# Pooled attention with a Mish feed-forward: sum and reciprocal placed ahead of VectorE's copy, first low parts subtracted on GpSimd, the first feed-forward unit issued earlier

## The chip, the cores and the metric

The kernel runs on one core of one Trainium2 chip. The metric is device microseconds of one execution, as the median of several runs. The engines are called by their names in the profile: PE is TensorE (PEld its weight loads), DVE is VectorE, ACT is ScalarE, POOL is GpSimd, SP is SyncE, which only issues DMAs here.

## The reference

```python
# q, k, v: (4, 8, 1152, 64) float32; w_in (512, 2048), w_out (2048, 512)
q_pool = q.reshape(B, H, S // 2, 2, D).mean(axis=3)          # 576 pooled queries a head
scores = np.matmul(q_pool, k.transpose(0, 1, 3, 2)) / sqrt(D)
attn = softmax(scores)                                        # rows of 1152
x = np.matmul(attn, v)  ->  (2304 tokens, 512)
h = x @ w_in
y = (h * np.tanh(softplus(h))) @ w_out                        # Mish, then the projection
```

## The kernel before, in words

The kernel first does the attention, then the feed-forward part. The 32 heads are worked in 16 pairs. A pair has nine query tiles of 128 rows (`TILES`; the last one holds the 64-row rests of both heads), so there are 144 tiles, numbered `r`. All engines walk one loop of steps, and `step` s handles tile s in its first stages and older tiles in the later ones:

- PE `scores(s)`: eight matmul instructions (sixteen for the ninth tile) into the four banks `s_ps`, in two pieces j = 0 and 1. Piece j waits for the exponentials of the tile before (`exp_done`), which empty its banks.
- DVE `max_piece(s, 0)`, `(s, 1)`, then `max_tile(s)`: the negative row maximum of each piece, and the lower of both (`low`).
- ACT `exps(s, 0)`, `(s, 1)`: exp of each piece with its own maximum, and the piece sums. `shrinks(s)` computes the factors that bring both pieces to one maximum.
- POOL `weigh(r)`: a tiny product into `row_sum`. DVE `sum_tile(r)`: the sum of it (`sums`) and the reciprocal (`recip`), two steps after the maxima (`SUM_LAG = 2`). POOL `normalize(r)`: a tiny product (`factor`) and the big one over the 1152 columns of `probs`. POOL's order is `weigh(r + 1)`, `normalize(r)`, and once a pair `sum_q`, which adds neighbouring queries for the pair after the next, ahead of `weigh(r + 1)` at r % 9 == 6.
- PE `turn(s)`: transposes the tile s - 5 (`LAG = 5`) into the three banks `ring`, and in six of nine steps a third of the next pair's keys or queries with them. ACT copies the first and third bank to `pT`, DVE's `keep_turned` the second.
- PE `values(u, j)`: a part of the product with v for a unit u of four or five tiles, into `o_ps`. PE's order in a step is scores, values, turn. ACT's `keep_x` moves a finished unit to `xT`.

The steps of a pair are counted from 0 to 8. In steps 0, 6 and 8 of a pair `turn` carries no keys or queries.

The feed-forward part multiplies in parts of reduced precision: `x_hi` is x rounded to fp32r, `x_lo` the remainder, and the same for `w_in` and `w_out`. The first pieces are prepared during the attention. `W_AT` names twelve steps, every second one from 108 to 130: ACT rounds a 128x256 piece of `w_in` in it. `X_AT` names eight steps at the end of the attention for the pieces of `x`. DVE subtracts each piece one step later, at the head of its step, ahead of the maxima. `hidden(0)` and `hidden(1)`, the first two units of x @ w_in (24 matmuls each), are put between the last steps of the attention by `HIDDEN_AT`; after step 152 PE only does feed-forward work.

At the start, all keys and all queries of the first pair are transposed and copied before `scores(0)`. SP's queue loads, in order: half of the keys of pair 0, queries and keys of pair 1, v of two pairs, the 4 MB of `w_in`, and then the queries of pair 2.

Of the kernel before, what the change touches and what calls it, by code (L numbers as in the profile page):

```python
# [5 lines left out]
F32 = mybir.dt.float32  # L6
F32R = mybir.dt.float32r
ALU = mybir.AluOpType
# [9 lines left out]
def pooled_attention_mish_ffn(nc, q, k, v, w_in, w_out, out):  # L18
# [38 lines left out]
    SUM_LAG = 2  # L57
    VISITS = [[(0, 2), (2, 4), (4, 6), (6, 8), (8, 9)], [(0, 3), (3, 5), (5, 7), (7, 9)]]
    K_AT = [1, 2, 4]
    Q_AT = [3, 5, 7]  # L60

# [14 lines left out]
    def prep_of(step):  # L76

        p = step // 9 + 1
        if p >= PAIRS:
            return None, 0  # L80
        if step % 9 in K_AT:
            return "keys", 3 * p + K_AT.index(step % 9)
        if step % 9 in Q_AT:
            return "queries", 3 * p + Q_AT.index(step % 9)
        return None, 0
# [24 lines left out]
    with ctx:  # L110
# [200 lines left out]
        HIDDEN_AT = [N_TILES, N_TILES + 2]  # L311
# [6 lines left out]
        X_AT = [N_TILES - 8 + n for n in range(8)]  # L318
# [49 lines left out]
        def load_q_pair(eng, p):  # L368
            eng.dma_start(q_raw[:].rearrange("p a i x d -> p a (i x d)"), q_main_d(p)).then_inc(q_loaded, 16)
            for h in range(2):  # L370
                eng.dma_start(q_tail[h * TAIL:(h + 1) * TAIL].rearrange("p x d -> p (x d)"),
                              q_tail_d(p, h)).then_inc(q_loaded, 16)
# [4 lines left out]
        def _(sp):  # L377
# [5 lines left out]
            def load_q(p):  # L383
                wait(sp, q_summed, p)
                load_q_pair(sp, p)
# [6 lines left out]

            load_k(0, (0,))
# [38 lines left out]
        def _(pool):  # L432
# [32 lines left out]

            sum_q(1)
            weigh(0)
            for r in range(N_TILES):
                if r % 9 == 6 and r // 9 + 2 < PAIRS:
                    sum_q(r // 9 + 2)  # L470
                if r + 1 < N_TILES:
                    weigh(r + 1)
                normalize(r)

        @block.tensor
        def _(pe):
# [28 lines left out]
            def scores(r):  # L505

                p, (h, n) = r // 9, TILES[r % 9]
                if r % 9 == 0:
                    pe.wait_ge(k_done, 3 * (p + 1))
                    pe.wait_ge(q_done, 3 * (p + 1))  # L510
                for j in range(2):
                    if r > 0:
                        pe.wait_ge(exp_done, 2 * (r - 1) + j + 1)
                    for half in range(2):
                        rows = slice(half * HALF, (half + 1) * HALF)
                        for g in (0, 1) if h is None else (h,):
                            dst = scores_of(j)[:, half] if h is not None else scores_of(j)[g * TAIL:(g + 1) * TAIL, half]
                            last = pe.matmul(dst, qT[p % 2][rows, q_cols(g, n)], kT[p % 2][rows, k_cols(g, half, j)],  # L518
                                             start=True, stop=True)
                        last.then_inc(s_full, 1)  # L520
# [160 lines left out]
            for i in range(3):  # L681
                turn_queries(i)

            for step in range(STEPS):
                if step < N_TILES:
                    scores(step)
                for u, j in visits(step):
                    values(u, j)
                turn(step)
                if step in HIDDEN_AT:  # L690
                    hidden(HIDDEN_AT.index(step))
# [7 lines left out]
        def _(act):  # L699
# [82 lines left out]
            load_q_pair(act, 0)  # L782
# [3 lines left out]
            for i in range(3):  # L786
                keep_queries(i)
            for step in range(STEPS):
# [9 lines left out]
                if step < N_TILES:  # L798
                    exps(step, 0)
                    exps(step, 1)  # L800
                for u, j in visits(step):
                    if j == len(VISITS[u % 2]) - 1:
                        keep_x(u)
# [22 lines left out]
        def _(dve):  # L826
# [24 lines left out]
            def w_in_lo_part(n):  # L851
                dve.wait_ge(w_in_hi_done, w_in_parts(n))
                dve.tensor_tensor(w_in_lo[:, n], w_in_raw[:, n], w_in_hi[n][:].bitcast(F32),
# [6 lines left out]

            def first_x_lo_part(n):
                a, cols = x_piece(n)
                dve.wait_ge(x_hi_done, n + 1)
                dve.tensor_tensor(x_lo[:, a, cols], xT[:, a, cols], x_hi[:, a, cols].bitcast(F32),
                                  ALU.subtract).then_inc(x_lo_done, 1)

            def first_w_in_lo_part(i):
                n, a = w_piece(i)
                dve.wait_ge(w_in_hi_done, i + 1)
                dve.tensor_tensor(w_in_lo[:, n, a], w_in_raw[:, n, a], w_in_hi[n][:, a].bitcast(F32),  # L870
                                  ALU.subtract).then_inc(w_in_lo_done, 1)
# [23 lines left out]
            for step in range(STEPS):  # L895
                if step - 1 in W_AT:
                    first_w_in_lo_part(W_AT.index(step - 1))
                if step - 1 in X_AT:
                    first_x_lo_part(X_AT.index(step - 1))
                if step < N_TILES:  # L900
                    max_piece(step, 0)
                    max_piece(step, 1)
                    max_tile(step)
                if 0 <= step - LAG < N_TILES:
                    keep_turned(step - LAG)
                if 0 <= step - SUM_LAG < N_TILES:
                    sum_tile(step - SUM_LAG)
# [37 lines left out]
```

## Time and profile before

| | |
|---|---|
| median of 3 runs | 879.75 us (878.96 to 880.31) |
| the profiled execution: its time, its span | 880.2 us, 877.9 us |
| PE busy | 852.1 us, 97% |
| PEld busy | 610.4 us, 70% |
| DVE busy | 454.1 us, 52% |
| ACT busy | 473.4 us, 54% |
| POOL busy | 396.9 us, 45% |
| attention, to the last copy of its output | 0 to 491 us |
| feed-forward alone | 491 to 878 us |

Busy shares are means over both parts. In the attention POOL, ACT and DVE work 70 to 90% of the time; in the feed-forward part PE works alone but for short pieces. A line of the profile gives an instruction's source line, engine and operation, what it writes and reads, and in brackets how long its engine was idle before it and who ended that.

### The profile page before, as it was taken

How to read it: one execution, taken by the hardware profiler on the slowest of the kernel's cores; microseconds unless marked ns; L12 is line 12 of the kernel's file. 1: busy time of each engine (PE TensorE's matmuls, PEld its weight loads, DVE VectorE, ACT ScalarE, POOL GpSimd, SP SyncE). 2: the span in 40 equal slices, each digit the busy share in tenths (PEclk: the TensorE clock that was granted, in tenths of full speed). 3: DMA queues.
4: the chain of work that ended last, by engine and by line, in shares of the span. 5: the costliest groups of instructions: out<-in, count | busy, mean ns of one | idle time of the engine just before them, and what ended most of it. 6: DMA issues, size and time to landing. Idle time of an engine off the chain costs nothing.

```text
span 877.9 us, 19365 instructions
## 1 busy us (share of the span) xinstructions
PE 852.1 (97%) x7406; PEld 610.4 (70%) x7406; DVE 454.1 (52%) x976; ACT 473.4 (54%) x1245; POOL 396.9 (45%) x484
## 2 busy tenths in 40 slices
PE   5899999999999999999999999999999999999998
PEld 3566656666666665555556688888888888888996
DVE  2777877778777877888783433311121112111210
ACT  4889988998899988888883421220012001200121
POOL 1889988898888988898784000000000000000000
PEclk8999999999999999999999999999999999999999
DMA  7922231222313232122100500010001000100011
GB/s 155 254 56 75 64 83 42 69 69 71 82 30 83 59 80 61 51 64 48 28 3 1 192 1 1 1 48 1 1 1 48 1 1 1 48 1 1 1 49 25
DMA packets 92315, 42.67 MB, mean 49 GB/s; under 512 B 77632, under 2 KB 83776, under 8 KB 92224
## 3 DMA queue, kind: packets, MB, share of 16 engines
q1 hardware_dynamic: 90576, 40.55, 17.7%
q10 hardware_dynamic: 1648, 0.89, 0.5%
q8 instruction: 60, 0.98, 0.4%
q14 instruction: 31, 0.25, 0.1%
HBM read 36.70 MB, written 4.72 MB: 47 GB/s over the span
## 4 chain that ended last, share of the span: by engine, by line
PE 91%; DVE 2%; ACT 2%; POOL 2%; issue 1%; DMA 1%; SPq 0%; ACTq 0%; POOLq 0%; DVEq 0%
PE o_ps L626 17%; PE s_ps L518 16%; PE ring L561 8%; PE s_ps L650 8%; PE s_ps L651 7%; PE s_ps L652 7%; PE ring L672 5%; PE ring L673 5%; PE ring L671 5%; PE ring L572 3%; PE o_ps L672 2%; PE o_ps L671 2%; PE o_ps L673 2%; PE ring L566 1%; ACT probs L718 1%
## 5 line engine op out<-in xcount | busy, mean ns | idle before, releaser
L464 POOL TENSOR_TENSOR probs<-probs,factor 128x1152 f32<-128x1152 f32 x144 | 303.6, 2108 | 11.3
L718 ACT ACTIVATE probs<-s_ps,neg_max 128x576 f32<-128x576 f32 x288 | 211.8, 744 | 41.5 <-DVE neg_max L831 39.0
L831 DVE TENSOR_REDUCE neg_max<-s_ps 128x1 f32<-128x576 f32 x288 | 205.4, 752 | 13.1 <-PE s_ps L518 11.6
L518 PE MATMUL s_ps<-kT,qT 64*128 64x288 f32 (+1 forms) x1280 | 187.5, 430 | 7.5 <-ACT probs L718 6.5
L773 ACT ACTIVATE t_sb<-s_ps 128x1024 f32<-128x1024 f32 x36 | 36.9, 1026 | 252.9 <-PE s_ps L652 252.9
L626 PE MATMUL o_ps<-pT,v 128*64 128x320 f32 (+1 forms) x1152 | 170.8, 418 | 2.5 <-ACT pT L734 2.1
L882 DVE CAST g_hi<-t_sb 128x1024 fp32r<-128x1024 f32 x36 | 25.0, 694 | 264.1 <-PE ring L673 261.7
L561 PEld LDWEIGHTS ring<-ident,probs 64*128 64x128 f32 x2304 | 109.5, 138 | 64.5 <-issue 60.6
L849 DVE COPY pT<-ring 128x512 f32<-128x512 f32 x144 | 99.5, 691 | 88.7 <-PE ring L561 87.2
L734 ACT ACTIVATE pT<-ring 128x512 f32<-128x512 f32 (+1 forms) x288 | 126.4, 440 | 27.8 <-PE ring L561 24.2
L626 PEld LDWEIGHTS o_ps<-pT,v 128*64 128x64 f32 x1152 | 70.6, 136 | 87.2 <-ACT pT L734 56.8
L561 PE MATMUL ring<-ident,probs 64*128 64x64 f32 x2304 | 128.7, 229 | 2.1 <-ACT qT L708 1.4
L518 PEld LDWEIGHTS s_ps<-kT,qT 64*128 64x128 f32 (+1 forms) x1280 | 102.4, 179 | 35.1 <-ACT probs L718 27.3
L650 PE MATMUL s_ps<-x_hi,w_in_hi 128*128 128x512 f32 (+1 forms) x320 | 118.0, 369 | 0.6 <-ACT xT L743 0.6
L652 PE MATMUL s_ps<-x_hi,w_in_lo 128*128 128x512 f32 (+1 forms) x320 | 117.7, 368 | 0.0
L651 PE MATMUL s_ps<-x_lo,w_in_hi 128*128 128x512 f32 (+1 forms) x320 | 117.7, 368 | 0.0
L671 PE MATMUL ring<-w_out_hi,g_hi 128*128 128x512 f32 x208 | 80.9, 389 | 0.0
L672 PE MATMUL ring<-w_out_lo,g_hi 128*128 128x512 f32 x208 | 80.9, 389 | 0.0
L673 PE MATMUL ring<-w_out_hi,g_lo 128*128 128x512 f32 x208 | 80.9, 389 | 0.0
L650 PEld LDWEIGHTS s_ps<-x_hi,w_in_hi 128*128 128x128 f32 x320 | 60.3, 188 | 11.3 <-ACT xT L743 1.2
L652 PEld LDWEIGHTS s_ps<-x_hi,w_in_lo 128*128 128x128 f32 x320 | 60.4, 189 | 10.0
L651 PEld LDWEIGHTS s_ps<-x_lo,w_in_hi 128*128 128x128 f32 x320 | 60.3, 188 | 10.1
(56 smaller groups left out, 945.8 us busy)
## 6 DMA issues: line engine op xcount, KB each, us to landing
v<-in_v_dram SPq DMA_DIRECT2D x32, 288.0 KB, 3.9
q_raw<-in_q_dram SPq DMA_DIRECT2D x15, 512.0 KB, 3.5
k_raw<-in_k_dram SPq DMA_DIRECT2D x62, 80.0 KB, 2.5
w_in_raw<-in_moe_w_in_dram SPq DMA_DIRECT2D x8, 512.0 KB, 8.1
w_out_raw<-in_moe_w_out_dram SPq DMA_DIRECT2D x8, 512.0 KB, 5.8
out_dram<-o_sb SPq DMA_DIRECT2D x16, 256.0 KB, 2.3
k_raw<-in_k_dram SPq DMA_DIRECT2D x62, 64.0 KB, 2.5
q_tail<-in_q_dram SPq DMA_DIRECT2D x30, 32.0 KB, 3.3
```

Of the source, the lines that this page charges most:

```text
L464: pool.tensor_tensor(pieces, pieces, by, ALU.mult).then_inc(p_ready, 1)
L518: last = pe.matmul(dst, qT[p % 2][rows, q_cols(g, n)], kT[p % 2][rows, k_cols(g, half, j)], start=True, stop=True)
L561: return pe.transpose(ring[half][:, t * HALF:(t + 1) * HALF], probs[r % N_P][rows, t * PART:(t + 1) * PART], ident[rows, rows])
L626: last = pe.matmul(o_ps[h * HALF:(h + 1) * HALF, 0:w], v_sb[p % 2][:, t, h, :], pT[u % 2][:, t, h * w:(h + 1) * w], start=(t == 0), stop=( ...
L650: pe.matmul(o, hi, x_hi[:, a, 0:tok], start=(a == 0), stop=False)
L651: pe.matmul(o, hi, x_lo[:, a, 0:tok], start=False, stop=False)
L652: last = pe.matmul(o, lo, x_hi[:, a, 0:tok], start=False, stop=(a == KT_N - 1))
L671: pe.matmul(o, g_hi[i % 2][:, rows], w_out_hi[g][:, m, :], start=first, stop=False)
L672: pe.matmul(o, g_hi[i % 2][:, rows], w_out_lo[g][:, m, :], start=False, stop=False)
L673: last = pe.matmul(o, g_lo[i % 2][:, rows], w_out_hi[g][:, m, :], start=False, stop=end)
L718: act.activation(probs[r % N_P][:].rearrange("p (a c) -> p a c", a=2)[:, :, j * PW:(j + 1) * PW], scores_of(j), ACT.Exp, bias=neg_max[:, r ...
L831: dve.reduce_max(neg_max[:, r % N_S, j:j + 1], scores_of(j), axis=AX.XY, negate=True).then_inc(max_done, 1)
```

## The change

Four edits, and some that belong to them:

1. DVE: `sum_tile(step - 2)` comes ahead of `keep_turned(step - 5)` in each step, where it came behind it.
2. The twelve first low parts of `w_in` and the eight of `x` are subtracted by POOL, behind `normalize(step - 2)`, where DVE did it one step after ACT's rounding. `X_AT` begins one step earlier, with step 135.
3. `hidden(0)` is issued in step 144 ahead of that step's values, where it came behind its turn; `hidden(1)` in step 147 ahead of the values, where it came at the end of step 146.
4. The start: `scores(0)` comes behind the first third of the queries; the other two thirds are transposed and copied behind it, and `scores` of tiles 2 and 6 wait for them. Pair 1's keys and queries are turned in steps 2 to 7. One `q_tail` of pair 0 is loaded by SP ahead of its keys, where ACT's queue issued both.

```diff
+    FIRST_QUERIES = {0: 1, 2: 2, 6: 3}
     K_AT = [1, 2, 4]
     Q_AT = [3, 5, 7]
+    FIRST_K_AT = [2, 3, 4]
+    FIRST_Q_AT = [5, 6, 7]
...
-        HIDDEN_AT = [N_TILES, N_TILES + 2]
+        HIDDEN_AT = [N_TILES, N_TILES + 3]
...
-        X_AT = [N_TILES - 8 + n for n in range(8)]
+        X_AT = [N_TILES - 9 + n for n in range(8)]
...
+            load_q_tail(sp, 0, 0)
             load_k(0, (0,))
...
+            def first_x_lo_part(n):
+                a, cols = x_piece(n)
+                pool.wait_ge(x_hi_done, n + 1)
+                pool.tensor_tensor(x_lo[:, a, cols], xT[:, a, cols], x_hi[:, a, cols].bitcast(F32),
+                                  ALU.subtract).then_inc(x_lo_done, 1)
+
+            def first_w_in_lo_part(i):
+                n, a = w_piece(i)
+                pool.wait_ge(w_in_hi_done, i + 1)
+                pool.tensor_tensor(w_in_lo[:, n, a], w_in_raw[:, n, a], w_in_hi[n][:, a].bitcast(F32),
+                                  ALU.subtract).then_inc(w_in_lo_done, 1)
...
                 normalize(r)
+                if r + 2 in W_AT:
+                    first_w_in_lo_part(W_AT.index(r + 2))
+                if r + 2 in X_AT:
+                    first_x_lo_part(X_AT.index(r + 2))
...
                 if r % 9 == 0:
                     pe.wait_ge(k_done, 3 * (p + 1))
-                    pe.wait_ge(q_done, 3 * (p + 1))
+                if r % 9 in FIRST_QUERIES:
+                    pe.wait_ge(q_done, 3 * p + FIRST_QUERIES[r % 9])
...
-            for i in range(3):
+            turn_queries(0)
+            scores(0)
+            for i in range(1, 3):
                 turn_queries(i)
             for step in range(STEPS):
-                if step < N_TILES:
+                if 0 < step < N_TILES:
                     scores(step)
+                if step in HIDDEN_AT:
+                    hidden(HIDDEN_AT.index(step))
                 for u, j in visits(step):
                     values(u, j)
                 turn(step)
-                if step in HIDDEN_AT:
-                    hidden(HIDDEN_AT.index(step))
...
             for step in range(STEPS):
-                if step - 1 in W_AT:
-                    first_w_in_lo_part(W_AT.index(step - 1))
-                if step - 1 in X_AT:
-                    first_x_lo_part(X_AT.index(step - 1))
                 if step < N_TILES:
                     max_piece(step, 0)
                     max_piece(step, 1)
                     max_tile(step)
+                if 0 <= step - SUM_LAG < N_TILES:
+                    sum_tile(step - SUM_LAG)
                 if 0 <= step - LAG < N_TILES:
                     keep_turned(step - LAG)
-                if 0 <= step - SUM_LAG < N_TILES:
-                    sum_tile(step - SUM_LAG)
```

On DVE, in the stretch in which pieces of `w_in` are prepared, a step reads like this before: the copy of the second bank, sum, reciprocal, then in every second step the subtraction, and the two maxima.

```order
L849 COPY pT_71<-ring 128x8x64
L840 TENSOR_REDUCE sums<-row_sum 128x1
L844 RECIPROCAL recip<-sums 128x1
L870 TENSOR_TENSOR w_in_lo<-w_in_raw,w_in_hi_119 128x256
L831 TENSOR_REDUCE neg_max<-s_ps 128x1 x2
L835 TENSOR_REDUCE low<-neg_max 128x1
L849 COPY pT_71<-ring 128x8x64
```

In the changed kernel the same stretch of DVE's order has the sum and the reciprocal between `low` and the copy, and no subtraction.

```order
L862 TENSOR_REDUCE neg_max<-s_ps 128x1 x2
L866 TENSOR_REDUCE low<-neg_max 128x1
L871 TENSOR_REDUCE sums<-row_sum 128x1
L875 RECIPROCAL recip<-sums 128x1
L880 COPY pT_70<-ring 128x8x64
L862 TENSOR_REDUCE neg_max<-s_ps 128x1 x2
```

On POOL the subtraction now stands behind the big product of every second tile, ahead of the next `row_sum`; here a pair's `sum_q` stands just ahead.

```order
L473 TENSOR_TENSOR probs_66<-probs_66,factor 128x1152
L453 TENSOR_TENSOR q_sum<-q_raw 128x512 x2
L455 TENSOR_TENSOR q_sum<-q_tail 128x128
L463 TENSOR_TENSOR row_sum<-piece_sum,shrink 128x2
L468 TENSOR_TENSOR factor<-shrink,recip 128x2
L473 TENSOR_TENSOR probs_67<-probs_67,factor 128x1152
L484 TENSOR_TENSOR w_in_lo<-w_in_raw,w_in_hi_120 128x256
L463 TENSOR_TENSOR row_sum<-piece_sum,shrink 128x2
```

On PE, at the end of the attention, the last scores, values and the turn of tile 138 are followed in the program before by the next values and the turn of tile 139, and then by `hidden(0)`.

```order
L518 MATMUL s_ps<-kT_58,qT_60 64x288 x8
L626 MATMUL o_ps<-pT_71,v_72 64x320 x4
...
L566 MATMUL ring<-ident,probs_64 128x64
L626 MATMUL o_ps<-pT_70,v_73 64x256 x4
L561 MATMUL ring<-ident,probs_65 128x64 x2
...
L566 MATMUL ring<-ident,probs_65 128x64
L650 MATMUL s_ps<-x_hi,w_in_hi_119 128x512
```

In the changed kernel `hidden(0)` follows the turn of tile 138 at once, and the values and the next turn come behind it.

```order
L544 MATMUL s_ps<-kT_58,qT_60 64x288 x8
L652 MATMUL o_ps<-pT_71,v_72 64x320 x4
L587 MATMUL ring<-ident,probs_64 128x64 x2
...
L592 MATMUL ring<-ident,probs_64 128x64
L676 MATMUL s_ps<-x_hi,w_in_hi_119 128x512
```

## Rows read from the trace of the kernel before

**Rows 1.** Windows: stretch, then busy us per engine, granted clock, DMA share, GB/s.
```profile
151.31:179.13 27.82, 27.82 (x356) 17.31 (x354) 21.80 (x54) 24.83 (x73) 24.73 (x31) 1.00 0.27 66
346.04:435.47 89.43, 85.71 (x1057) 50.83 (x1054) 73.85 (x174) 76.62 (x230) 76.10 (x91) 1.00 0.20 48
435.47:464.96 29.49, 27.49 (x321) 15.24 (x317) 25.03 (x65) 25.75 (x81) 23.52 (x30) 1.00 0.10 22
```

**Rows 2.** Timeline, steps 0 and 1 of a pair: start us, duration us, engine, line.
```profile
151.31 1.19 PE L518 MATMUL s_ps<-kT,qT 64*128 64x288 f32 x8
...
151.45 0.69 DVE L849 COPY pT<-ring 128x512 f32<-128x512 f32 x1 [0.69 <-PE ring L561]
151.50 2.51 POOL L444 TENSOR_TENSOR q_sum<-q_raw 128x512 f32<-128x512 f32 x2
...
152.33 1.42 DVE L831 TENSOR_REDUCE neg_max<-s_ps 128x1 f32<-128x576 f32 x2
...
153.78 0.15 DVE L835 TENSOR_REDUCE low<-neg_max 128x1 f32<-128x2 f32 x1
153.85 0.73 ACT L718 ACTIVATE probs<-s_ps,neg_max 128x576 f32<-128x576 f32 x1
...
154.06 1.18 PE L518 MATMUL s_ps<-kT,qT 64*128 64x288 f32 x6
...
154.37 0.21 POOL L454 TENSOR_TENSOR row_sum<-piece_sum,shrink 128x2 f32<-128x2 f32 x1
...
154.72 0.30 PEld L518 LDWEIGHTS s_ps<-kT,qT 64*128 64x128 f32 x4 [0.42 <-ACT probs L718]
```

**Rows 3.** Timeline, step 2 of the pair, whose scores follow a turn with keys.
```profile
157.24 1.25 PE L518 MATMUL s_ps<-kT,qT 64*128 64x288 f32 x8
...
158.05 0.76 DVE L831 TENSOR_REDUCE neg_max<-s_ps 128x1 f32<-128x576 f32 x1
```

**Rows 4.** Timeline, step 6 of the pair, POOL's wait.
```profile
170.79 0.20 POOL L459 TENSOR_TENSOR factor<-shrink,recip 128x2 f32<-128x2 f32 x1 [1.27 <-DVE recip L844]
```

**Rows 5.** Timeline, the first subtraction of `w_in` and what follows.
```profile
349.53 2.11 POOL L464 TENSOR_TENSOR probs<-probs,factor 128x1152 f32<-128x1152 f32 x1
...
349.80 2.12 DVE L870 TENSOR_TENSOR w_in_lo<-w_in_raw,w_in_hi 128x256 fp32r<-128x256 f32 x1
...
353.51 0.51 PE L518 MATMUL s_ps<-kT,qT 64*128 64x288 f32 x2 [1.31 <-ACT probs L718]
```

**Rows 6.** Groups by line and shape: count, busy us, mean ns.
```profile
L444 POOL TENSOR_TENSOR q_sum<-q_raw 128x512 f32<-128x512 f32 x30 | 37.7, 1279 | 12.1 <-PE ring L501 11.2 <-DMA q_tail<-in_q_dram 0.9
L870 DVE TENSOR_TENSOR w_in_lo<-w_in_raw,w_in_hi 128x256 fp32r<-128x256 f32 x12 | 9.3, 777 | 0.0
L446 POOL TENSOR_TENSOR q_sum<-q_tail 128x128 f32<-128x128 f32 x15 | 6.8, 456 | 0.0
L864 DVE TENSOR_TENSOR x_lo<-xT,x_hi 128x256 fp32r<-128x256 f32 x8 | 3.2, 405 | 0.0
L891 DVE TENSOR_TENSOR q_sum<-q_raw 128x512 f32<-128x512 f32 x2 | 1.3, 688 | 6.8 <-DMA q_tail<-in_q_dram 6.8
L893 DVE TENSOR_TENSOR q_sum<-q_tail 128x128 f32<-128x128 f32 x1 | 0.3, 282 | 0.0
```

**Rows 7.** Timeline, the first values after the last scores.
```profile
464.96 0.44 PE L626 MATMUL o_ps<-pT,v 128*64 128x256 f32 x2 [1.37 <-ACT pT L734]
```

**Rows 8.** Timeline, the start, and the queries of pair 2.
```profile
11.33 1.13 ACT L708 ACTIVATE qT<-ring 128x384 f32<-128x384 f32 x2
...
13.24 1.24 PE L518 MATMUL s_ps<-kT,qT 64*128 64x288 f32 x8 [0.67 <-ACT qT L708]
...
14.05 0.76 DVE L831 TENSOR_REDUCE neg_max<-s_ps 128x1 f32<-128x576 f32 x1 [5.77 <-PE s_ps L518]
...
40.37 2.50 POOL L444 TENSOR_TENSOR q_sum<-q_raw 128x512 f32<-128x512 f32 x2 [0.89 <-DMA q_tail<-in_q_dram]
...
43.48 0.16 DVE L840 TENSOR_REDUCE sums<-row_sum 128x1 f32<-128x3 f32 x1 [0.81 <-POOL row_sum L454]
```

More of the change, by code:

```diff
@@ L80, in prep_of @@
             return None, 0
[L81 to L84, printed above, removed]
+        k_at, q_at = (K_AT, Q_AT) if step >= 9 else (FIRST_K_AT, FIRST_Q_AT)
+        if step % 9 in k_at:
+            return "keys", 3 * p + k_at.index(step % 9)
+        if step % 9 in q_at:
+            return "queries", 3 * p + q_at.index(step % 9)
         return None, 0
@@ L366, in load_k_half, with load_q_main, load_q_tail @@
             eng.dma_start(k_raw[rows, t:KB, 1, :], k_d[p, 0, rows, t:KB]).then_inc(k_loaded, 16)
-        def load_q_pair(eng, p):
+        def load_q_main(eng, p):
             eng.dma_start(q_raw[:].rearrange("p a i x d -> p a (i x d)"), q_main_d(p)).then_inc(q_loaded, 16)
-            for h in range(2):
-                eng.dma_start(q_tail[h * TAIL:(h + 1) * TAIL].rearrange("p x d -> p (x d)"),
-                              q_tail_d(p, h)).then_inc(q_loaded, 16)
+        def load_q_tail(eng, p, h):
+            eng.dma_start(q_tail[h * TAIL:(h + 1) * TAIL].rearrange("p x d -> p (x d)"),
+                          q_tail_d(p, h)).then_inc(q_loaded, 16)
         block = ctx.enter_context(nc.Block())
@@ L384, in load_q @@
                 wait(sp, q_summed, p)
-                load_q_pair(sp, p)
+                load_q_main(sp, p)
+                for h in range(2):
+                    load_q_tail(sp, p, h)
             def load_v(p):
@@ L780, in keep_y @@
                     act.activation(o_sb[i % 2][:], y_ps[tt][:], ACT.Copy).then_inc(y_read, 1)
-            load_q_pair(act, 0)
+            load_q_main(act, 0)
+            load_q_tail(act, 0, 1)
             load_k_half(act, 0, 1)
@@ L785, in _ @@
                 keep_keys(i)
-            for i in range(3):
-                keep_queries(i)
+            keep_queries(0)
             for step in range(STEPS):
@@ L800, in _ @@
                     exps(step, 1)
+                if step == 0:
+                    keep_queries(1)
+                    keep_queries(2)
                 for u, j in visits(step):
@@ L852, in w_in_lo_part @@
                 dve.wait_ge(w_in_hi_done, w_in_parts(n))
+                dve.wait_ge(w_in_lo_done, w_in_parts(n - 1))
                 dve.tensor_tensor(w_in_lo[:, n], w_in_raw[:, n], w_in_hi[n][:].bitcast(F32),
```

10 lines of the change are left out of this document (removed).

## The prediction

> **What bounds the kernel now.** I read the busy shares first: PE 97%, nothing else above 54%. That mean hides two stages. In the feed-forward part PE is busy throughout and no edit touches it. In the attention all four engines are close to full, so there I looked for the places where PE waits, and who makes it wait. The windows come next: a pair in the steady stretch takes 27.82 us, and PE is busy in all of it; the three pairs in which pieces of w_in are prepared take 89.43 us, or 5.97 us more than three steady ones; and 29.49 us pass from the first scores of the last pair to the first values after the last scores [rows 1].
>
> "PE busy" of 27.82 us does not say that PE never waits, since a matmul held between two others is counted in their row. The timeline shows it. In step 1 of a pair PE's weight load for the second piece of the scores sits idle 0.42 us for ACT's exp [rows 2]. The loop behind it: scores at 151.31, maxima at 152.33, second exp at 153.85; PE starts the next scores at 154.06, but loads the weights of their second piece only at 154.72, its matmuls 0.06 behind, at the end of that exp. A piece takes about 0.48 us (an estimate from the 1.19 us of both), so it could have begun at 154.54: PE loses some 0.23 us. The late link is DVE. Its maxima begin 1.02 us behind the scores here, though where it had nothing else in hand they began 0.81 us behind [rows 8], and 0.81 in a step whose scores follow a turn with keys [rows 3]. In the 1.02 DVE does the copy (from 151.45), the sum and the reciprocal: 0.88 us to the maxima, of which the copy is 0.69 [rows 2]. So sum and reciprocal cost 0.19 us behind the copy, while ahead of it DVE sat idle 0.69 us waiting for the transposes [rows 2].
>
> **Edit 1, sum and reciprocal ahead of the copy.** They move into that idle time. In steps 0, 6 and 8 the maxima come 0.2 us earlier; in the six others PE's scores, not DVE, already hold them at 0.81, so nothing is won. Of the three only step 0 has a PE wait behind it: 0.2 us a pair. Over the ten pairs from the third to the twelfth that is 2.0 us, and 0.6 us over the three with w_in. Pair 2 is told below, the last one with edit 2.
>
> What the edit adds is a wait: the sum needs POOL's row_sum of that tile, and the copy, then the next maxima, now queue behind it on DVE. In most steps row_sum is there long before. After the queries' sum it is not: POOL does q_sum from 151.50 and row_sum only at 154.37, done 154.58, while DVE is free at 153.94, behind `low` at 153.78 [rows 2]. As it stands this would cost 0.64 us of wait. But POOL comes to q_sum earlier too: in steps 6 to 8 it idles for the reciprocal, 1.27 us in step 6 [rows 4], and with the reciprocal ahead of the copy it comes earlier. With scores at 0, the reciprocal reaches POOL at 0.81 + 1.45 (maxima to low) + 0.6 (low, sum, reciprocal and the hand-overs, an estimate from their 0.15 us each) = 2.86 us. Counting POOL forward from step 6 with that, q_sum ends 1.1 us earlier against its pair, and row_sum is ready 0.4 us before DVE asks. I cost it at nothing; the margin is thin.
>
> **Edit 2, the pieces of w_in.** Of DVE's twelve subtractions most take 0.41 us, as the eight of x do, yet their mean is 0.777 [rows 6]: one that began while POOL was in its big product took 2.12 us and ended with it, and PE's next scores then sat idle 1.31 us [rows 5]. With no such instruction left on DVE nothing can be held this way. The whole excess of 5.97 us is the ceiling. ACT's roundings stay; I leave a tenth of the excess to them, 0.6 us. The Trainium skill, SBUF — State Buffer, section Who interferes with whom, says that a DVE instruction with two SBUF inputs contends with a GpSimd instruction that reads SBUF; the trace agrees, 2.12 against 0.41 us.
>
> The price is POOL's. No row shows POOL subtracting 256 columns. Its adds take 1.279 us for 512 columns and 0.456 for 128 [rows 6], so 256 take 0.456 + 0.823 / 3 = 0.73 us; I take 0.72. Bounds: 0.46, the shorter add, below, and 1.28, the longer one, above, since no row shows POOL writing fp32r. DVE pays nothing for it: 405 ns for 256 fp32r columns against 282 and 688 for 128 and 512 f32 ones, which interpolate to 417 [rows 6]. A steady pair leaves POOL 27.82 - 24.73 = 3.1 us idle [rows 1], and a pair now gets 4.5 pieces, 3.2 us. POOL becomes just full. Followed tile by tile, about 2.5 us each ((24.73 - 2.9) / 9, and gaps), its row_sum is late for DVE once, behind the last q_sum, by about 0.3 us. So 5.97 + 0.6 - 0.6 - 0.3 = 5.7 us won.
>
> A page speaks against the move: the Trainium skill, GPSIMD Engine Reference, section Engine selection, has a two-input elementwise operation about twice as slow on GpSimd and advises VectorE; twice 0.405 would be 0.81 us, and the sum smaller by 20 x 0.09 = 1.8 us.
>
> **Edit 2 for x, with edit 3.** In the last pair DVE's subtraction delays the maxima in nearly every step; that goes, and PE would need some 23.6 us for eight steps. But POOL now takes 2.5 + 0.72 = 3.2 us a step. The last piece of x is ready 2.86 + 7 x 3.2 + 3.1 (factor, product and subtraction) = 28.4 us after the pair's first scores, and `hidden(0)` needs it. Before, the values began at 29.49 [rows 1], after 1.37 us of idle PE [rows 7]; now hidden(0) begins at 28.45 in their place, and the values and the turn behind it. PE's work is the same, so 1.0 us is won. `hidden(1)` keeps its place in PE's order: the end of step 146 and the head of step 147 are one spot.
>
> **Edit 4, the start.** The first scores wait for the third copy of queries [rows 8]. Two copies of 0.57 us (1.13 for two) leave the path, and the keys may land up to 0.6 us earlier, as ACT's queue issues one DMA less ahead of them: I take 0.3. So scores begin 1.4 us earlier. This gain does not last. At 40.37 POOL idles for the queries of pair 2 [rows 8], which land behind 4 MB of w_in; earlier work waits there longer. They land 0.3 us earlier at most as SP's chain starts earlier, so POOL's row_sum comes 0.3 us earlier, and DVE, which stood at the sum until 43.48 [rows 8], stands there again, now with the copy and the maxima behind it: work of 0.6 us comes after the wait instead of before. Before, the maxima could follow that sum by some 0.6 us, at 44.1; now 43.18 + 0.36 (sum and reciprocal) + 0.61 (copy) = 44.15. Nothing, or -0.1 us.
>
> **Sum.** 2.0 + 5.7 + 1.0 - 0.1 = 8.6 us, or 880.2 - 8.6 = 871.6 for the profiled execution. That execution is 0.45 us above the median shown, so the median is 871.2 us.
>
> **Rivals.**
> (A) POOL's pieces are dear. What POOL has at hand for free is spent at 0.72, so every further 0.1 us costs 12 x 0.1 in the w_in stretch and 8 x 0.1 before hidden(0), 2.0 us together. The gain is gone at 0.72 + 8.6 / 20 = 1.15 us; at 1.28 us the kernel takes 879.75 - 8.6 + 11.2 = 882.4, slower. For it: no row of POOL with fp32r output. Against: DVE pays nothing.
> (B) POOL's margin of 0.4 us at q_sum does not exist, and DVE waits once a pair. The next maxima then come 0.64 + 0.36 + 0.61 behind 153.94, at 155.55, against 154.87; 0.21 of the 0.68 us is slack, so 0.47 us a pair over thirteen pairs, 6.1 us: 877.3. For it: the present order of times. Against: POOL's idle times just before.
> (C) The start's gain lasts, because the queries of pair 2 land earlier or the wait is overtaken: 1.4 us more, 869.7. Against: POOL's 0.89 us of idle time for that DMA.
> (D) The moves do nothing: DVE's order is covered and POOL eats what DVE gives: 879.75. The excess of 5.97 us speaks against it.
>
> **Chances.** As summed, with POOL's piece between 0.62 and 0.85: 58%, 868.5 to 874. C: 15%. B in whole or in part: 11%. A: 11%, of it 7% slower than now. D: 5%. About 0.2% (1.8 us) is what a measurement can tell from no change. Faster 86%, same 6%, slower 8%. The range runs from the sum with C to B: 868.2 to 877.3.
>
> **What would show it.** In the changed profile the twelve pieces on POOL near 0.72 us; three w_in pairs near 83.7 us; a steady pair at 27.6 us; first scores near 11.8 us but the eleventh tile's maxima still near 44 us; hidden(0) about 28.4 us after the last pair's first scores, released by POOL. A total of DVE waits for row_sum above 2 us behind pair 2 would prove B, pieces above 0.9 us A. A granted clock below full level in more than the present start would upset all sums.

## The result, and the profile after

The changed kernel takes 870.5 us (868.26 to 871.71, four runs), the kernel before 880.0 us beside it: a ratio of 0.9887, 95% interval 0.9869 to 0.9904. Predicted were 871.2 us. The profiled execution takes 869.36 us with a span of 867.6 us, where it was 880.2 and 877.9. Each ratio here and in the table below is against executions of the kernel before that were taken beside that kernel, with one slow one of 2834.71 us left out, so it is not quite the quotient of the medians shown.

The windows of the changed kernel come first, with the columns of [rows 1]: a steady pair, the three pairs with pieces of `w_in`, and the stretch from the last pair's first scores to `hidden(0)`.

```profile
150.04:177.61 27.57, 27.57 (x356) 17.29 (x354) 22.23 (x54) 25.04 (x74) 24.77 (x31) 1.00 0.27 66
343.01:426.50 83.49, 83.44 (x1057) 51.66 (x1054) 66.91 (x162) 77.31 (x230) 81.19 (x104) 1.00 0.22 52
426.50:454.67 28.17, 26.48 (x320) 15.23 (x317) 22.76 (x55) 26.15 (x81) 27.07 (x35) 1.00 0.11 23
```

Against [rows 1] a steady pair is 0.25 us shorter and the `w_in` stretch 5.94 us. POOL is now busy in 81.19 of the 83.49 us. To see how the whole gain splits, here are the three windows from the third pair's first scores to the end, first of the kernel before,

```profile
67.86:346.04 278.18, 278.00 (x3506) 172.84 (x3504) 217.99 (x540) 250.25 (x722) 247.28 (x301) 1.00 0.27 66
346.04:435.47 89.43, 85.71 (x1057) 50.83 (x1054) 73.85 (x174) 76.62 (x230) 76.10 (x91) 1.00 0.20 48
435.47:877.90 442.43, 434.70 (x2306) 352.70 (x2302) 120.93 (x163) 98.28 (x166) 30.39 (x36) 1.00 0.07 22
```

and then of the changed one, whose middle window stands above.

```profile
67.32:343.01 275.69, 275.63 (x3506) 172.90 (x3504) 222.26 (x540) 250.39 (x722) 247.74 (x301) 1.00 0.27 66
426.50:867.60 441.10, 433.66 (x2306) 352.67 (x2302) 118.77 (x153) 98.37 (x166) 34.06 (x41) 1.00 0.07 22
```

Ten pairs give 278.18 - 275.69 = 2.49 us, the three with `w_in` 5.94, the tail 442.43 - 441.10 = 1.33, and the start 67.86 - 67.32 = 0.54. Together 10.3 us, the whole difference of the spans. The first three repeat between executions, the start does not (run 5).

Steps 0 and 1 of a steady pair in the changed kernel's timeline, which answer to [rows 2]:

```profile
150.04 1.19 PE L544 MATMUL s_ps<-kT,qT 64*128 64x288 f32 x8
...
150.18 0.69 DVE L880 COPY pT<-ring 128x512 f32<-128x512 f32 x1 [0.43 <-PE ring L587]
...
150.82 1.42 DVE L862 TENSOR_REDUCE neg_max<-s_ps 128x1 f32<-128x576 f32 x2
...
151.71 0.19 POOL L463 TENSOR_TENSOR row_sum<-piece_sum,shrink 128x2 f32<-128x2 f32 x1
...
152.35 0.15 DVE L871 TENSOR_REDUCE sums<-row_sum 128x1 f32<-128x3 f32 x1
...
152.78 1.19 PE L544 MATMUL s_ps<-kT,qT 64*128 64x288 f32 x8
...
153.22 0.30 PEld L544 LDWEIGHTS s_ps<-kT,qT 64*128 64x128 f32 x4 [0.18 <-ACT probs L746]
```

The maxima begin 0.78 us behind the scores, not 1.02. PE's weight load waits 0.18 us for the exp, not 0.42. And the row sum behind `sum_q` is ready at 151.90, 0.45 us before DVE asks for it: 0.4 was predicted, and rival B hung on this margin.

The groups of the pieces and of the queries' sums on POOL, and of DVE's sums, from the changed kernel's lines by form (count, busy us, mean ns, idle before and releaser):

```profile
L453 POOL TENSOR_TENSOR q_sum<-q_raw 128x512 f32<-128x512 f32 x30 | 37.5, 1272 | 15.7 <-PE ring L526 13.8 <-DMA q_tail<-in_q_dram 1.9
L871 DVE TENSOR_REDUCE sums<-row_sum 128x1 f32<-128x3 f32 x144 | 21.2, 147 | 5.3 <-POOL row_sum L463 5.2
L484 POOL TENSOR_TENSOR w_in_lo<-w_in_raw,w_in_hi 128x256 fp32r<-128x256 f32 x12 | 8.8, 730 | 0.0
L478 POOL TENSOR_TENSOR x_lo<-xT,x_hi 128x256 fp32r<-128x256 f32 x8 | 5.8, 727 | 0.0
```

A piece costs POOL 730 and 727 ns. The interpolation between two rows of f32 adds gave 0.73: writing fp32r costs it nothing either.

The end of the last pair in the changed kernel's timeline (before: [rows 7]):

```profile
452.97 0.69 DVE L880 COPY pT<-ring 128x512 f32<-128x512 f32 x1 [0.43 <-PE ring L587]
...
453.80 0.73 POOL L478 TENSOR_TENSOR x_lo<-xT,x_hi 128x256 fp32r<-128x256 f32 x1
...
454.67 0.47 PE L676 MATMUL s_ps<-x_hi,w_in_hi 128*128 128x512 f32 x1 [1.69 <-POOL x_lo L478]
```

`hidden(0)` waits for POOL's last piece of x, 1.69 us of idle PE. What the next values read was copied by 453.9.

The start and the queries of pair 2 in the changed kernel's timeline (before: [rows 8]):

```profile
11.44 2.29 PE L544 MATMUL s_ps<-kT,qT 64*128 64x288 f32 x8 [0.67 <-ACT qT L736]
...
27.78 1.32 SPq L374 DMA_DIRECT2D q_raw<-in_q_dram  x1
...
39.59 2.50 POOL L453 TENSOR_TENSOR q_sum<-q_raw 128x512 f32<-128x512 f32 x2 [1.91 <-DMA q_tail<-in_q_dram]
...
42.69 0.16 DVE L871 TENSOR_REDUCE sums<-row_sum 128x1 f32<-128x3 f32 x1 [2.35 <-POOL row_sum L463]
```

The first scores begin 1.80 us earlier but last 2.29 us where they lasted 1.24. POOL then idles 1.91 us for the queries of pair 2, where it idled 0.89, and DVE 2.35 us for the row sum behind them, where it idled 0.81.

### The profile page after: what moved, and what is told of

Read it like the earlier page. It is cut to its first block, busy times and chain, and to the rows that moved or that the text cites. A ratio compares the mean times of both kernels' runs of the same rounds, so it can differ in the third digit from the quotient of the medians.

```text
span 867.6 us, 19401 instructions
## 1 busy us (share of the span) xinstructions
PE 845.9 (98%) x7406; PEld 611.5 (70%) x7406; DVE 449.6 (52%) x956; ACT 474.3 (55%) x1245; POOL 407.5 (47%) x504
## 4 chain that ended last, share of the span: by engine, by line
PE 93%; POOL 3%; ACT 1%; DVE 1%; issue 1%; DMA 0%; ACTq 0%; POOLq 0%
PE o_ps L652 17%; PE s_ps L544 17%; PE ring L587 9%; PE s_ps L676 8%; PE s_ps L677 8%; PE s_ps L678 8%; PE ring L697 5%; PE ring L698 5%; PE ring L699 5%; PE ring L598 3%; PE o_ps L697 2%; PE o_ps L698 2%; PE o_ps L699 2%; POOL probs L473 2%; PE ring L592 1%; DVE neg_max L862 1%
## 5 line engine op out<-in xcount | busy, mean ns | idle before, releaser
L544 PE MATMUL s_ps<-kT,qT 64*128 64x288 f32 (+1 forms) x1280 | 182.6, 427 | 3.3 <-ACT probs L746 2.6
L762 ACT ACTIVATE pT<-ring 128x512 f32<-128x512 f32 (+1 forms) x288 | 126.0, 439 | 32.3 <-PE ring L587 28.4
L544 PEld LDWEIGHTS s_ps<-kT,qT 64*128 64x128 f32 (+1 forms) x1280 | 104.4, 180 | 24.0 <-ACT probs L746 12.1
```

## The experiments

Twelve runs follow; run 5 is the changed kernel once more. In this table "rest" is the span less the start of the third pair's scores, both from the one profiled execution of each kernel. It repeats to 0.2 us in the five profiles of kernels that have the same code behind the third pair (changed, 5, 7, 10 and 12) where the start does not, so it can carry differences that the medians can't.

| kernel | median us (lowest to highest) | ratio to before [95%] | third pair at | rest |
|---|---|---|---|---|
| before | 880.0 | 1 | 67.86 | 810.04 |
| changed | 870.5 (868.26 to 871.71) | 0.9887 [0.9869, 0.9904] | 67.32 | 800.28 |
| 1 order alone | 891.47 (890.28 to 893.22) | 1.0128 [1.0107, 1.015] | 66.98 | 822.12 |
| 2 POOL alone | 873.4 (872.81 to 874.15) | 0.9922 [0.9905, 0.9939] | 67.44 | 803.76 |
| 3 two inputs | 875.3 (873.99 to 875.98) | 0.9941 [0.9922, 0.996] | 66.59 | 807.41 |
| 4 one input | 870.63 (868.8 to 871.67) | 0.9883 [0.9861, 0.9906] | 69.43 | 800.47 |
| 5 changed, again | 869.85 (868.82 to 874.02) | 0.9891 [0.9872, 0.9911] | 66.85 | 800.25 |
| 6 hidden back | 869.14 (868.0 to 872.36) | 0.9883 [0.9864, 0.9903] | 71.03 | 799.57 |
| 7 start back | 871.09 (870.13 to 872.76) | 0.9902 [0.9887, 0.9917] | 67.50 | 800.20 |
| 8 x sooner | 868.28 (867.22 to 869.91) | 0.9862 [0.9843, 0.9881] | 69.41 | 798.69 |
| 9 POOL twice | 885.22 (883.65 to 887.55) | 1.0057 [1.0041, 1.0073] | 69.03 | 814.77 |
| 10 queries first | 867.19 (866.34 to 869.38) | 0.9855 [0.9832, 0.9878] | 64.36 | 800.14 |
| 11 both | 865.25 (865.03 to 865.93) | 0.983 [0.9811, 0.9849] | 64.64 | 798.56 |
| 12 start back, queries first | 868.18 (867.97 to 868.64) | 0.9863 [0.9844, 0.9882] | 66.39 | 800.11 |

**1. Edit 1 alone**, on the kernel before.

```diff
+                if 0 <= step - SUM_LAG < N_TILES:
+                    sum_tile(step - SUM_LAG)
                 if 0 <= step - LAG < N_TILES:
                     keep_turned(step - LAG)
-                if 0 <= step - SUM_LAG < N_TILES:
-                    sum_tile(step - SUM_LAG)
```

> The kernel before with edit 1 alone: sum and reciprocal ahead of VectorE's copy; the subtractions stay on VectorE at the head of its step. Theory 1 (a VectorE subtraction with two SBUF inputs is held by GpSimd's product): with the reciprocal earlier, GpSimd's product begins about when VectorE reaches the subtraction, so nearly all twenty are held, each to near 2 us instead of 0.41. Steady pairs 27.57 us, but the three pairs with w_in longer than the 89.4 us of before, by some 10 us, the last pair by some 8; in all about 15 us slower than before, 890 to 897. Theory 2 (what was won is only VectorE's time): steady pairs as in theory 1, the subtractions keep their mean of 0.78 us or less, in all 2 to 3 us faster, 877.

The steady pairs take 27.57 us as in the changed kernel, but the kernel is 1.28% slower. The three pairs with `w_in` take 92.21 us, 2.8 us more than before, where some 10 were expected; most of the loss is in the last pair, whose first scores are 41.53 us ahead of `hidden(0)`, where they were 31.21 ahead of it. The groups by form show the held pieces:

```profile
L870 DVE TENSOR_TENSOR w_in_lo<-w_in_raw,w_in_hi 128x256 fp32r<-128x256 f32 x12 | 17.2, 1430 | 0.0
L864 DVE TENSOR_TENSOR x_lo<-xT,x_hi 128x256 fp32r<-128x256 f32 x8 | 16.5, 2058 | 0.0
```

DVE's pieces of x take 2.06 us instead of 0.41 [rows 6]. The timeline of the last pair of this kernel says why.

```profile
445.16 2.11 POOL L464 TENSOR_TENSOR probs<-probs,factor 128x1152 f32<-128x1152 f32 x1
445.33 2.22 DVE L864 TENSOR_TENSOR x_lo<-xT,x_hi 128x256 fp32r<-128x256 f32 x1
```

In the kernel before, the same two stand the other way round:

```profile
448.17 0.17 DVE L844 RECIPROCAL recip<-sums 128x1 f32<-128x1 f32 x1
448.25 0.41 DVE L864 TENSOR_TENSOR x_lo<-xT,x_hi 128x256 fp32r<-128x256 f32 x1
448.79 2.11 POOL L464 TENSOR_TENSOR probs<-probs,factor 128x1152 f32<-128x1152 f32 x1
```

The reciprocal releases POOL's big product. Before, the subtraction follows the reciprocal at once and is done before the product begins. With the reciprocal ahead of the copy, the product has begun when DVE reaches the subtraction, and DVE is held until it ends. In this kernel's last pair PE is busy for only 10.23 of the 12 us between 450 and 462 us, and the granted clock is 0.86 there, which is part of the loss. Edit 1 needs edit 2.

**2. Edit 2 alone**, on the kernel before (the pieces on POOL, `X_AT` one step earlier; order, start and `hidden` as before).

```diff
                 normalize(r)
+                if r + 2 in W_AT:
+                    first_w_in_lo_part(W_AT.index(r + 2))
+                if r + 2 in X_AT:
+                    first_x_lo_part(X_AT.index(r + 2))
```

> The kernel before with edit 2 alone: the twenty subtractions on GpSimd, VectorE's order and all else as before. Both theories expect steady pairs at 27.82 us. Theory 1: the excess of 5.97 us over the three pairs with w_in falls below 1 us, and the end of the attention is 1 to 1.5 us shorter, so 872.5 to 874. Theory 2: the excess falls by what VectorE spent, 12 x 0.41 = 4.9 us at most, less what was covered, so 875 to 877.

The steady pair stays at 27.82 us (27.81 over ten), the `w_in` stretch falls to 84.42 us, both as expected. Of the 9.76 us that the rest loses in the changed kernel, this edit alone gives 810.04 - 803.76 = 6.28. Edit 1 alone costs 12.08. The two do not add.

**3 and 4. What of a DVE instruction is held.** The changed kernel with twelve unused DVE instructions of 256 columns where the pieces of `w_in` used to be: with two SBUF inputs in 3, with one in 4.

```diff
+                if step - 1 in W_AT:
+                    same = ident[:].unsqueeze(1).to_broadcast([PART, 2, PART])
+                    dve.tensor_tensor(spare[:, W_AT.index(step - 1) % 3], same, same, ALU.subtract)
...
+                    dve.reduce_max(spare[:, n:n + 1], same, axis=AX.XY)
```

> The changed kernel with twelve more instructions on VectorE, at the head of steps 109 to 131 where the subtractions of w_in stood: a subtraction of 256 columns with both inputs in SBUF, whose result nobody reads. Theory 1: most of the twelve last 1.5 to 2 us, and hold the maxima behind them; 12 to 16 us slower than the changed kernel, 883 to 887. Theory 2: each lasts 0.41 us and delays the maxima by 0.4 us, of which a part is covered: 2 to 4 us slower, 873 to 875.

> The changed kernel with twelve more instructions on VectorE in the same places: a maximum over 256 columns with one SBUF input, whose result nobody reads. Both theories: about 0.4 us each, none held, 2 to 4 us slower than the changed kernel, 873 to 875. If these too last 1.5 to 2 us, it is not the second input that matters.

The twelve in each kernel, from its groups by form:

```profile
L919 DVE TENSOR_TENSOR spare<-ident 128x256 f32<-128x256 f32 x12 | 12.1, 1007 | 0.0
```

```profile
L920 DVE TENSOR_REDUCE spare<-ident 128x1 f32<-128x256 f32 x12 | 4.9, 409 | 0.0
```

Both sizes were missed. The two-input one is held, up to 2.13 us, but six of the twelve last 0.67 us or less, as the product was nearly over when they began. The median, 875.3 us, lies just above the range of theory 2 and far below the 883 to 887 us of theory 1, so it is the durations, and not the time, that speak for theory 1. The `w_in` stretch takes 89.13 us, 5.6 more than in the changed kernel. The rest grows by 7.1 us, and of this 1.6 us stand behind `hidden(0)` and are not the hold: its wait is 1.69 us as in the changed kernel, but the granted clock is 0.69 in the stretch behind it, where it was 1.00 in the changed kernel.

```profile
459.56:465.00 5.44, 5.44 (x17) 4.32 (x18) 0.32 (x2) 0.00 (x0) 4.68 (x6) 0.69 0.00 0
```

The one-input one is never held: all twelve last 0.41 us, and 4.9 us of added DVE work costs 0.2 us. The two also differ in what they write, 256 columns and one. The copies of line 880 settle that: they have one input, write 512 columns, and 96 of the 144 in the changed kernel begin while POOL is in its product; these last 671 to 693 ns, the others 672 to 692. So it is the second input that matters, not the write. In the kernel before, four of the twelve pieces were held (2.12, 2.06, 1.17 and 0.73 us), and the four steps that they delayed take 4.2 us more than the same steps of a steady pair. That is the greater part of the 5.97 us; the other 1.8 us were not taken apart.

**5. The changed kernel again**, beside the next three.

> The changed kernel itself, run again beside the next three, so that these can be compared with it on one chip. Both theories: 868.3 to 871.7 us, as its four times so far. If the wait for the queries of pair 2 makes this spread, a profile that is longer or shorter by some us shows it in the step from the eleventh to the twelfth scores (2.3 us of DVE's wait for row_sum in the profile at hand, at 42.69 us), and nowhere else.

The rest is 800.25 after 800.28 us; the times run from 868.8 to 874.0. So the spread lies ahead of the third pair. The seven profiles of kernels with the start of edit 4 and SP's queue untouched (changed, 3, 4, 5, 6, 8, 9) have the third pair at 66.59 to 71.03 us. In all seven the twelfth scores come 5.70 to 5.72 us behind the start of POOL's sum for pair 2, and that sum begins at 38.87 to 40.83 us, when its queries have landed. So the twelfth scores follow this DMA, however early the first scores were. From there to the third pair it takes 22.0 us in three of them (changed, 3, 5), at a granted clock of 1.00, but 22.9 to 24.6 us in the other four, whose granted clock is 0.50 or 0.51 between 46 and 48 us. The expectation placed the spread in the one wait alone; a part of it is what comes behind the wait.

**6. `hidden` back behind the turns** (edit 3 undone alone).

```diff
-        HIDDEN_AT = [N_TILES, N_TILES + 3]
+        HIDDEN_AT = [N_TILES, N_TILES + 2]
...
-                if step in HIDDEN_AT:
-                    hidden(HIDDEN_AT.index(step))
                 for u, j in visits(step):
                     values(u, j)
                 turn(step)
+                if step in HIDDEN_AT:
+                    hidden(HIDDEN_AT.index(step))
```

> The changed kernel with edit 3 undone alone: hidden(0) and hidden(1) behind the turns of steps 144 and 146 again. Theory 1, the prediction's: the last piece of x is what hidden(0) waits for, and values and the turn are of use behind it; undoing it costs about as much as the tail gained by more than its earlier scores, up to 1 us (871.5 for 870.5). Theory 2, from the profile after: PE sits idle 1.69 us for POOL's last piece of x ahead of hidden(0), while the values and the turn that stand behind it have their inputs (the kept pT at 453.9 us, hidden(0) at 454.67). Ahead of it they fill this idle time: they take from about 453.95 to 455.7, so hidden(0) starts 1.0 us later with 1.75 us of work already done: about 0.7 us faster than the changed kernel, 869.8.

The rest is 0.68 us shorter, as theory 2 worked out. Its timeline shows the values beside POOL's last piece, and `hidden(0)` behind the turn with no wait:

```profile
457.50 0.73 POOL L478 TENSOR_TENSOR x_lo<-xT,x_hi 128x256 fp32r<-128x256 f32 x1
457.64 1.08 PE L652 MATMUL o_ps<-pT,v 128*64 128x256 f32 x8 [0.95 <-ACT pT L762]
...
459.36 0.50 PE L676 MATMUL s_ps<-x_hi,w_in_hi 128*128 128x512 f32 x1
```

So edit 3 is a loss of 0.7 us in the trace as long as POOL's last piece is late. The medians, 869.14 and 869.85, agree but could not show it by themselves.

**7. The start back** (edit 4 undone alone: `FIRST_QUERIES = {0: 3}`, `scores(0)` behind all three thirds, the keys and queries of pair 1 at their old steps, both `q_tail` on ACT's queue).

> The changed kernel with edit 4 undone alone: all queries are turned before the first scores, both q_tail on ACT's queue. Theory 1, the prediction's, that the wait for the queries of pair 2 (behind 4 MB of w_in) takes the start's gain back: first scores 1.8 us later, near 13.2 us, but the scores of the third pair at most 0.5 us later, and the median 0 to 0.6 us above the changed kernel. Theory 2, that the start's gain is kept: 1.4 to 1.8 us above it, about 872.2.

First scores at 13.21 instead of 11.47 us, the third pair at 67.50 instead of 66.85 (kernel 5): 0.65 us kept of 1.74. The medians say 1.2 us, with intervals that overlap, between the ranges of the two theories. Some 0.5 us of it lies outside the span: the measured time is 1.8 us above the span in each of the six executions of run 5, and 1.9 to 2.4 us above it in the five of this run. Why was not tried. Read with run 12.

**8. POOL's pieces of x one turn earlier.**

```diff
-                if r + 2 in X_AT:
-                    first_x_lo_part(X_AT.index(r + 2))
+                if r + 3 in X_AT:
+                    first_x_lo_part(X_AT.index(r + 3))
```

> The changed kernel with each of POOL's eight subtractions of x one turn earlier in POOL's order, behind the big product of the tile before. Theory 1: POOL's last piece is the only thing that hidden(0) waits for (1.69 us of idle PE), so it starts about 26.7 us behind the last pair's first scores instead of 28.17, and the median is some 1.4 us below the changed kernel, 869.1. Theory 2: POOL is then the late one elsewhere (row_sum later by 0.73 us in the first step of the stretch, or the piece waits for ACT's rounding and blocks POOL): no gain or a loss up to 0.7 us.

`hidden(0)` starts 26.61 us behind the pair's first scores instead of 28.17, with 0.12 us of idle PE ahead of it instead of 1.69, and the rest is 1.56 us shorter than kernel 5's. So no other wait took the place of the one for POOL's last piece.

**9. Each of POOL's pieces twice**, the first into an unused place.

```diff
+                pool.tensor_tensor(spare[:, n % 3], xT[:, a, cols], x_hi[:, a, cols].bitcast(F32), ALU.subtract)
...
+                pool.tensor_tensor(spare[:, i % 3], w_in_raw[:, n, a], w_in_hi[n][:, a].bitcast(F32), ALU.subtract)
```

> The changed kernel in which POOL does each of its twenty subtractions twice; the first goes to a spare place and is not used. Theory 1, the prediction's rival A: POOL has nothing at hand any more at 0.73 us a piece, so every further microsecond of POOL is one of the kernel. In the stretch with w_in POOL is busy 81.19 of 83.49 us; 12 x 0.73 = 8.8 us more make 90.0 to 92.3 us of it. Ahead of hidden(0) come 8 x 0.73 = 5.8 us. Together 12.3 to 14.6 us over 869.9: 882 to 884.5 us, slower than before the change. Theory 2: other engines' waits leave POOL slack in each step, and the pieces fill it: 872 to 876 us.

20 x 0.727 = 14.5 us of added POOL work, and a rest that is 814.77 - 800.25 = 14.5 us longer: slower than the kernel before the change. The agreement is partly luck. The `w_in` stretch takes 7.06 us more for 8.7 us of work, none of it in its first pair (27.77 us), and `hidden(0)` comes 5.78 us later for 5.8. Another 1.6 us stand behind `hidden(0)`, in the windows of this kernel around its start at 469.30:

```profile
455.34:469.30 13.96, 7.92 (x101) 3.94 (x97) 6.79 (x18) 7.86 (x24) 13.72 (x20) 0.88 0.01 1
469.30:475.30 6.00, 6.00 (x19) 4.84 (x20) 0.32 (x2) 0.00 (x0) 4.67 (x6) 0.72 0.00 0
475.30:485.30 10.00, 10.00 (x100) 7.09 (x99) 2.82 (x6) 4.61 (x8) 2.30 (x2) 1.00 0.01 2
```

PE had sat idle 5.58 us for POOL; the granted clock is 0.72 in the six microseconds behind it, and the first matmul of `hidden(0)` lasts 0.76 us, 0.47 in the changed kernel. Run 3's clock also fell behind `hidden(0)`, after 1.69 us of idle PE, so the long idle time need not be the whole cause. Rival A's mechanism is confirmed: 12.8 of the 14.5 us of added work are paid directly. Only its condition (a dear piece) was not met.

**10. The queries of pair 2 ahead of `w_in`** on SP's queue.

```diff
+            load_q(2)
             for n in range(NG):
                 sp.dma_start(w_in_raw[:, n], w_in_d[n]).then_inc(w_in_loaded, 16)
             for p in range(2, PAIRS):
-                load_q(p)
+                if p > 2:
+                    load_q(p)
```

> The changed kernel with one thing moved on SP's queue: the three loads of the queries of pair 2 come ahead of the eight loads of w_in (4 MB). Theory 1: the wait of POOL's q_sum for them (1.91 us in the profile after, 6.07 in another run of nearly the same kernel) is what takes the start's gain back and what spreads the times from 868 to 874 us. With it gone the step from the eleventh to the twelfth scores takes 2.9 us instead of 4.4 to 8.6, the third pair's first scores come at 63 to 65.7 us instead of 66.9 to 71.0, and the median is 1.6 to 3.5 us below the changed kernel, 866.3 to 868.3, with less spread. Theory 2: the keys of pair 2, still behind w_in (their last load is issued at 38.2 us and needed at 44.0), or something else late takes its place: 869 to 870.

The timeline of this kernel:

```profile
36.29 2.50 POOL L455 TENSOR_TENSOR q_sum<-q_raw 128x512 f32<-128x512 f32 x2
...
39.39 0.16 DVE L873 TENSOR_REDUCE sums<-row_sum 128x1 f32<-128x3 f32 x1 [0.40 <-POOL row_sum L465]
...
41.66 0.14 PEld L589 LDWEIGHTS ring<-ident,probs 64*128 64x128 f32 x2 [0.38 <-DMA k_raw<-in_k_dram]
```

POOL's wait for the DMA is gone, DVE's wait for the row sum is 0.40 us instead of 2.35, PE's weight load waits 0.38 us for the keys of pair 2, and the step from the eleventh to the twelfth scores takes 2.95 us. The third pair begins at 64.36 us and the median is 2.7 us below kernel 5's. The rest does not move (800.14), so the whole gain is the start's. The times still run from 866.3 to 869.4 us, so this run by itself does not show less spread.

**11. Runs 8 and 10 together.**

> The queries of pair 2 ahead of w_in, as in the run before this one, and POOL's eight subtractions of x one turn earlier. The two gains lie in different stretches, so theory 1 has them add: 1.5 us below the run with the queries alone, 864.8 to 866.8, the best of all. Theory 2: one of the two was luck of the start in the runs so far, and the sum falls short of it: 868 and more.

865.25 us, with all four times within 0.9 us: 0.983 of the kernel before and 4.6 us below the changed kernel. The rest, 798.56, is that of run 8, the third pair at 64.64 near that of run 10; the gains add. It is the best version found.

**12. Run 10 with edit 4 undone.**

> The changed kernel with edit 4 undone and the queries of pair 2 ahead of w_in. Theory 1: the wait for these queries hid the start's gain, and without it edit 4 is worth what the first scores gain, 1.4 to 1.8 us: this kernel is that much slower than the one with the queries moved alone. Theory 2: the start's gain was kept or lost for another reason (the slower matmuls in the first 30 us): the two are within 0.6 us of each other, as the changed kernel and the one without edit 4 were within 1.2.

The third pair begins at 66.39 us against 64.36 and 64.64 in runs 10 and 11: by these three profiles edit 4 is now worth 1.8 to 2.0 us, no less than its first scores gained (13.23 against 11.81 and 11.53 us). But the profile of this run is the slowest of its four executions, and that of run 10 the fastest of its four. The medians of the two differ by only 1.0 us, between the two theories, and with the wait in place (runs 7 and 5) they differed by 1.2. Read the other way, moving the queries is worth 2.7 us with edit 4 (10 against 5) and 2.9 us without it (12 against 7); if the wait hid much of edit 4's gain, moving them would be worth clearly more with edit 4. So the profiles show that the twelfth scores follow the DMA, but the medians do not bear out that edit 4 gains more once the wait is gone. What it is worth stays open at about 1 us.

## Why the prediction was right, and where its steps were off

- **Edit 1, steady pairs: right, sized a little small.** 0.2 us a pair predicted, 0.25 measured: PE's weight load in step 1 waits 0.24 us less. It came in that one step. Run 1, with the same 27.57 us, shows that it belongs to edit 1 alone.
- **The wait that edit 1 adds (rival B): costed at nothing, and nothing was measured in steady pairs.** The margin came out as 0.45 for 0.4 us. DVE's waits for row sums total 5.2 us, nearly all in five places: 2.35 at pair 2's queries, 0.20 in the second pair with `w_in`, 0.93 and 0.61 in the third, and 1.06 beside `hidden(0)`. Behind pair 2 that is 2.8 us and more, above the 2 us that the prediction said would prove B. The sign was badly chosen: B was a wait in every pair, and the ten steady pairs have none. Where a single wait of 0.3 us was counted, the third pair with `w_in` takes 28.1 us against 27.6 to 27.8 in the two ahead of it. What the prediction did not see is that edit 1 without edit 2 is a loss, of 11.5 us.
- **Edit 2, `w_in`: 5.7 predicted, 5.94 measured** for the three pairs, 0.6 of the 5.7 being edit 1's; without edit 1 it is 5.01 (run 2). The hold is shown: a two-input DVE instruction is held, a one-input one is not (runs 3, 4), and the excess falls from 5.97 to 0.96 us when the pieces go (run 2). In the kernel before it made about 4.2 of the 5.97 us. The Trainium skill, SBUF — State Buffer, section Who interferes with whom, has just this condition, two SBUF inputs on DVE against a GpSimd instruction that reads SBUF; the trace agrees, 1.01 us against 0.41.
- **POOL's price: 0.72 predicted, 0.73 measured.** The slope of rival A, 2.0 us for each 0.1, comes out of run 9 as 1.8 without what followed `hidden(0)`. The factor of two of the Trainium skill, GPSIMD Engine Reference, section Engine selection, gave an estimate of 0.81 us; the trace has 0.73 / 0.405 = 1.8 times DVE's time.
- **The tail: right mechanism, 1.0 predicted, 1.33 measured.** The last piece came at 28.03 us behind the pair's first scores where 28.4 was worked out. The order of `hidden(0)` and the values was off: the prediction counted PE's work as the same in either order, and run 6 shows that this order costs 0.7 us, since the values could have used the idle time. With the old order the tail is 2.0 us shorter than before.
- **The start: -0.1 us predicted, and the medians agree.** The profile shows +0.54, but that is one execution of a stretch that differs by several us between executions. The rest fell by 9.8 us and the medians by 9.5 us (880.0 to 870.5) and, in run 5, 10.1 us (879.95 to 869.85), so the start is worth about nothing. That the twelfth scores follow the queries of pair 2 was right (run 5). "They land 0.3 us earlier at most" was a guess: POOL's sum began 0.78 us earlier in this profile, and between 38.87 and 40.83 us in the seven profiles with this start, where the kernel before had 40.37. The prediction treated as one number what varies by 2 us. That the wait hides a gain of edit 4 is not borne out by the medians (run 12).
- **The sum.** 8.6 us were predicted, 10.3 came in the span: 0.5 from steady pairs, 0.2 from `w_in`, 0.3 from the tail and 0.6 from the start more than predicted. The median is only 0.7 us below the forecast, mainly because the profiled execution was 1.1 us faster than the median. The lower end of the range, 868.2, is 1.5 us below the 869.7 of rival C and does not follow from the sums; the result does not hang on it.

## What to carry to other kernels

Moving an instruction that releases another engine also moves that engine's work against everything behind it: ask which SBUF reads will now overlap. Two edits that each look like a small gain can be a loss without each other, so size them together and try them apart. And when a kernel's times spread, split the span at a step: here everything behind the third pair repeats to 0.2 us, and the spread lies in the start, much of it in one DMA queued behind a large one and in the steps that follow its wait.

## What was not expected of the hardware

**A start that is faster can reach the third pair later.** Run 8 began its first scores at 11.59 us, 1.65 ahead of the kernel before, reached the tenth at 34.99 us, and then waited for the same DMA. Its timeline and windows:

```profile
40.80 2.48 POOL L453 TENSOR_TENSOR q_sum<-q_raw 128x512 f32<-128x512 f32 x2 [6.07 <-DMA q_tail<-in_q_dram]
...
45.08 0.28 PE L587 MATMUL ring<-ident,probs 64*128 64x64 f32 x2 [4.94 <-DVE pT L880]
...
46.50 2.29 PE L544 MATMUL s_ps<-kT,qT 64*128 64x288 f32 x8
```

```profile
40.00:44.00 4.00, 0.14 (x2) 0.00 (x0) 0.12 (x1) 0.00 (x0) 3.20 (x5) 1.00 0.22 49
44.00:46.00 2.00, 0.92 (x20) 0.95 (x22) 1.97 (x5) 0.48 (x1) 1.93 (x1) 0.83 0.39 127
46.00:48.00 2.00, 1.99 (x15) 1.55 (x14) 1.34 (x6) 2.00 (x8) 1.92 (x4) 0.50 0.49 172
48.00:50.00 2.00, 2.00 (x20) 0.76 (x18) 1.73 (x5) 1.50 (x4) 1.92 (x4) 0.82 0.00 0
```

PE sat idle 4.94 us, and behind that the granted clock is at its lower level, 1.2 GHz (0.50), for some microseconds; the third pair starts at 69.41 us, 1.55 us later than in the kernel before (67.86). The same low clock follows the wait in four of the seven profiles with this start (run 5). The Trainium skill, DMA: Bandwidth & Descriptors, section Queues, rings and completion order, says that each DMA engine takes the descriptors of a queue in order; the trace agrees: these queries are issued at 27.78 us behind `w_in` and reach POOL at 39.59, and ahead of it they make no wait.

**Matmuls at the lower rate while the record of the clock says 1.00.** The changed kernel's first eight score matmuls take 2.29 us where the kernel before took 1.24 [rows 8]. Their window:

```profile
11.44:13.73 2.29, 2.29 (x9) 1.31 (x10) 0.76 (x1) 0.12 (x1) 0.00 (x0) 1.00 0.45 102
```

The granted clock stands at 1.00, yet eight of the same shape last just as long at 46.50 us in run 8, where it stands at 0.50. The maxima begin 1.38 us behind these scores instead of 0.81, so about 0.6 us of the start's 1.8 is lost here. It is not edit 4 that does it: run 7, with edit 4 undone, has 2.29 us too, and runs 4, 8 and 10, with edit 4, have 1.24. Why was not tried.
